# Attention by blocks of time, then two feed-forward layers: scores six steps ahead instead of five, the block solve's transfers earlier, and the layer 1 weights split at the end of attention

**Trace summary.** How to read it: one execution, slowest core, us unless ns; L and a number is a source line. 1 busy time by engine, 2 the same in 40 slices (tenths; PEclk the granted TensorE clock), 3 DMA queues, 4 the chain that set the end, 5 groups by cost and what they waited for, 6 DMA issues and landing times.

```text
span 1115.5 us, 32945 instructions
## 1 busy us (share of the span) xinstructions
PE 947.0 (85%) x14112; PEld 897.9 (80%) x14112; DVE 636.5 (57%) x1088; ACT 428.9 (38%) x878; POOL 244.0 (22%) x475
## 2 busy tenths in 40 slices
PE   3259879679669669687689999999999999999997
PEld 3158768668568559687689999999999999999987
DVE  7437567448447447245664746647565565655644
ACT  2114343335235234222553534435344353543433
POOL 5864264245355255200000000000000000000000
PEclk9679899889789789889699999999999999999999
DMA  7245434534634533433400000000000000000000
GB/s 254 65 87 119 104 80 113 138 78 120 146 76 105 139 90 78 99 104 104 135 24 24 1 24 2 25 24 0 24 0 24 17 6 24 0 24 0 14 13 12
DMA packets 144210, 70.17 MB, mean 63 GB/s; under 512 B 119980, under 2 KB 129324, under 8 KB 144092
## 3 DMA queue, kind: packets, MB, share of 16 engines
q1 hardware_dynamic: 141980, 68.29, 24.1%
q10 hardware_dynamic: 2112, 0.13, 0.1%
HBM read 48.74 MB, written 19.66 MB: 61 GB/s over the span
## 4 chain that ended last, share of the span: by engine, by line
PE 53%; POOL 16%; DMA 12%; SPq 10%; issue 5%; DVE 3%; ACT 1%; ACTq 0%; POOLq 0%; DVEq 0%
POOL s_x L727 6%; PE acc L952 6%; POOL s_t L725 5%; PE acc L953 5%; PE acc L954 5%; DMA l_scr<-lb 5%; PE bank L952 5%; PE bank L954 5%; PE bank L953 5%; PE mid L952 4%; PE mid L954 4%; PE mid L953 4%; SPq L219 4%; DMA d_scr<-s_x 3%; POOL al L703 3%
## 5 line engine op out<-in xcount | busy, mean ns | idle before, releaser
L1182 POOL TENSOR_TENSOR stats<-stats 128x1 f32<-128x1 f32 x24 | 13.2, 551 | 565.7 <-DVE stats L1264 565.7
L1286 DVE SCALAR_TENSOR_TENSOR stage<-mid,slope 128x512 f32<-128x512 f32 x96 | 66.4, 692 | 110.1 <-ACT slope L1128 110.1
L952 PE MATMUL acc<-wo_h,act_h 128*128 128x320 f32 x384 | 122.4, 319 | 7.5 <-DVE act_l L1196 6.6
L1124 ACT ACTIVATE stage<-mid 128x512 f32<-128x512 f32 x96 | 57.3, 597 | 161.9 <-PE mid L1006 161.9
L953 PE MATMUL acc<-wo_h,act_l 128*128 128x320 f32 x384 | 119.3, 311 | 0.0
L954 PE MATMUL acc<-wo_l,act_h 128*128 128x320 f32 x384 | 119.2, 310 | 0.0
L323 PE MATMUL px<-dd,lb 64*64 64x64 f32 x768 | 38.1, 270 | 87.4 <-DMA dd<-d_scr 86.6
L952 PE MATMUL mid<-zT_h,w_h 128*128 128x256 f32 x384 | 108.5, 283 | 0.8 <-DVE zT_s L1196 0.8
L954 PE MATMUL mid<-zT_l,w_h 128*128 128x256 f32 x384 | 108.5, 283 | 0.0
L953 PE MATMUL mid<-zT_h,w_l 128*128 128x256 f32 x384 | 108.5, 283 | 0.0
L323 PEld LDWEIGHTS px<-dd,lb 64*64 64x64 f32 x768 | 34.9, 182 | 89.3 <-DMA dd<-d_scr 88.5
(11 more groups left out here) (136 smaller groups left out, 2490.8 us busy)
## 6 DMA issues: line engine op xcount, KB each, us to landing
wkb<-wkb_features_first SPq DMA_DIRECT2D x42, 242.5 KB
rvu<-rv_features_first SPq DMA_DIRECT2D x48, 160.0 KB
l_scr<-lb SPq DMA_DIRECT2D x24, 256.0 KB, 5.6
x_scr<-x SPq DMA_DIRECT2D x24, 256.0 KB, 4.6
sv<-v_time_first SPq DMA_DIRECT2D x48, 80.0 KB, 4.6
out<-y_sb SPq DMA_DIRECT2D x12, 320.0 KB, 2.3
al<-a_features_first SPq DMA_DIRECT2D x6, 512.0 KB
d_scr<-s_x SPq DMA_DIRECT2D x12, 256.0 KB, 2.2
```

Of the source, the lines that this page charges most:

```text
L952: pe.matmul(o, left[0], right[0], start=start, stop=False)
L1124: act.activation(neg[q % 2][:], mid[q % 2][:], ACT.Relu, scale=-1.0).then_inc(neg_ready, 1)
L1286: dve.scalar_tensor_tensor(out=act_f[q % 2][:], in0=mid[q % 2][:], scalar=0.0, in1=slope[q % 2][:], op0=ALU.max, op1=ALU.add).then_inc(act ...
```

**Timings so far.**

- time, median of 3 runs: 1119.46 us (1118.53 to 1119.67)
- profiled execution: 1117.3 us, span 1115.5 us
- TensorE matmul busy: 947.0 us (85%)
- VectorE, ScalarE, GpSimd busy: 636.5, 428.9, 244.0 us
- TensorE idle before `horner` (L323), for dd from DRAM: 86.6 us

**Task.**

```
y = zeros; state = zeros(B, H, 40, 40)                     # B 4, H 8, 768 steps in time
for t in range(768):
    y[t] = r[t] @ state
    Sa = einsum(state, a[t])                                # [B, H, 40]
    state = state * w[t][..., None] - outer(Sa, b[t]) + outer(v[t], k[t])
x = y as [3072, 320]
h = x @ w_in                                                # 320 -> 1024
s = h * softmax(h);  n = (s - mean(s)) / sqrt(var(s) + 1e-6) * g_ln
z = n @ w_out                                               # 1024 -> 320
h = z @ w2_in                                               # 320 -> 2048
out = (max(h, 0) + alpha * min(h, 0)) @ w2_out              # 2048 -> 320
```

**Change tried.**

`AHEAD` goes from 5 to 6, with rings one longer (prod, kbn, al). All scores now read `a_bd`, filled by ScalarE, and the transfers of a and wkb bring only the rows in use, onto cleared buffers. The first solve runs on VectorE, the others on GpSimd at even steps instead of odd ones. SyncE writes the inverse (`d_write`), sends the next pair's block (`l_write`) and reads the inverse (`d_read`) at the end of odd steps, and `l_read` moves to even steps. The layer 1 weights stay whole in `w1_raw` from steps 8 to 10 on; they are split behind steps 22 (ScalarE) and 23 (VectorE) into buffers that attention has left, and `w1_raw` then serves as slope, stage2 and soft0.

```diff
-    AHEAD = 5
+    AHEAD = 6
...
         def l_read(p):
-            wait(sp, solve_step, (p - 1) * SOLVE)
+            wait(sp, first_solve, SOLVE if p > 1 else 0)
+            wait(sp, solve_step, (p - 2) * SOLVE)
             sp.wait_ge(l_out[p % 2], use(p, 2, 32))
             lanes = l_scr[p].rearrange("l f x -> (l f x)").rearrange("(l x) -> l x", x=LANE)
             sp.dma_start(s_in[p % 2][:], lanes[:, 0:SB * T].rearrange("l (s t) -> l s t", t=T)[:, :, 0:SB])\
               .then_inc(l_back[p % 2], 16)
 
         def d_write(p):
-            sp.wait_ge(solve_step, (p + 1) * SOLVE)
+            if p == 0:
+                sp.wait_ge(first_solve, SOLVE)
+            else:
+                sp.wait_ge(solve_step, p * SOLVE)
             sp.dma_start(d_scr[p].rearrange("k l x -> l k x"),
                          s_x[:].rearrange("p k s t -> p k (s t)")).then_inc(d_out[p % 2], 16)
 
             load_a(1)
             sp.dma_start(masks[:], masks_in).then_inc(masks_loaded, 16)
             load_wkb(2)
-            for m in range(2, 6):
-                load_a(m)
+            load_a(2)
+            load_a(3)
+            load_wkb(3)
             l_write(0)
-            load_wkb(3)
+            load_a(4)
             l_read(0)
             load_wkb(4)
             for m in range(2):
                 load_v(m)
                 load_rv(m)
             l_write(1)
-            load_wkb(5)
-            l_read(1)
+            load_a(5)
             d_write(0)
             d_read(0, range(0, 2 * NB, 2))
+            l_read(1)
+            load_wkb(5)
+            load_a(6)
             load_wkb(6)
+            load_wkb(7)
+            d_write(1)
+            d_read(1)
+            l_write(2)
 
         def step(n):
-            if n % 2 == 0 and n + 2 < NG:
-                d_write((n + 2) // 2)
-            if n % 2 == 1 and n + 3 < NG:
-                l_read((n + 3) // 2)
-            if n + 6 < NG:
-                load_a(n + 6)
-            if n % 2 == 0 and n + 2 < NG:
-                d_read((n + 2) // 2)
             if n + 7 < NG:
-                load_wkb(n + 7)
+                load_a(n + 7)
+            if n % 2 == 0 and n + 4 < NG:
+                l_read((n + 4) // 2)
+            if n + 8 < NG:
+                load_wkb(n + 8)
             if n + 2 < NG:
                 load_v(n + 2)
             if n > 0:
                 save_y(n - 1)
             if n + 2 < NG:
                 load_rv(n + 2)
-            if n % 2 == 0 and n + 4 < NG:
-                l_write((n + 4) // 2)
+            if n % 2 == 1:
+                if n + 3 < NG:
+                    d_write((n + 3) // 2)
+                if n + 5 < NG:
+                    l_write((n + 5) // 2)
+                if n + 3 < NG:
+                    d_read((n + 3) // 2)
 
...
         def scores(m, piece):
 
             pe.wait_ge(kbT_ready, m + 1)
-            if m < 6:
-                pe.wait_ge(a_ready, 2 * m + 2)
-            else:
-                pe.wait_ge(a_bd_ready, 2 * (m - 6) + 2)
+            pe.wait_ge(a_bd_ready, 2 * m + 2)
             if m < AHEAD:
-                wait(pe, l_ready, 4 * (m - 2) + 4)
-                wait(pe, ka_ready, 4 * (m - 2) + 4)
+                before = m - 2 if m < AHEAD - 1 else m - 1
+                wait(pe, l_ready, 4 * before + 4)
+                wait(pe, ka_ready, 4 * before + 4)
             else:
                 pe.wait_ge(kbn_ready, 2 * m - 1 + piece)
-            left, banks = al[m] if m < 6 else a_bd, score_banks(m)
+            banks = score_banks(m)
             for i in range(4):
                 h = piece * 4 + i
                 for slot in range(2):
-                    ins = pe.matmul(banks[HR[slot], h * P:(h + 1) * P], kbT[m % 3][:, h, slot], left[:, :, h],
+                    ins = pe.matmul(banks[HR[slot], h * P:(h + 1) * P], kbT[m % 3][:, h, slot], a_bd[:, :, h],
...
         def prologue():
             pe.wait_ge(masks_loaded, 16)
-            for m in range(AHEAD):
+            for m in range(AHEAD - 1):
                 scores(m, 0)
                 scores(m, 1)
-                if m < AHEAD - 1:
-                    turn_kb(m)
-            horner(0, 0)
+                turn_kb(m)
+            for stage in range(4):
+                horner(0, stage)
+            scores(AHEAD - 1, 0)
+            scores(AHEAD - 1, 1)
+            right_side(0)
             turn_kb(AHEAD - 1)
-            for stage in range(1, 4):
-                horner(0, stage)
-            right_side(0)
 
...
+        def solve_first():
+
+            done = [0]
+
+            def link(ins):
+                ins.then_inc(first_solve, 1)
+                done[0] += 1
+                dve.wait_ge(first_solve, done[0])
+
+            rows = s_in[0]
+            dve.wait_ge(l_back[0], 16)
+            link(dve.tensor_copy(s_x[:, 0].rearrange("p a b -> p (a b)"), unit))
+            for s in range(SB - 1):
+                n_t, n_j = SB - 1 - s, s + 1
+                coef = rows[:, s, s + 1:].unsqueeze(2).to_broadcast([P, n_t, n_j])
+                row = s_x[:, 0, s, 0:n_j].unsqueeze(1).to_broadcast([P, n_t, n_j])
+                link(dve.tensor_tensor(s_t[:, 0:n_t, 0:n_j], coef, row, ALU.mult))
+                tgt = s_x[:, 0, s + 1:, 0:n_j]
+                link(dve.tensor_tensor(tgt, tgt, s_t[:, 0:n_t, 0:n_j], ALU.subtract))
+            link(dve.tensor_copy(s_x[:, 1], s_x[:, 0].rearrange("p a b -> p b a")))
 
         def front(m):
             scan(m)
             invert_products(m)
             scale_kb(m)
 
+        def mask_both(m):
+            mask_ka(m, 0)
+            mask_ka(m, 1)
+
         def prologue():
             dve.memset(seeds[:], 0.0).then_inc(seeds_set, 1)
             dve.wait_ge(seeds_set, 1)
             dve.memset(seeds[:, :, 0:1], 1.0).then_inc(seeds_set, 1)
+            dve.memset(al[0][:], 0.0).then_inc(al_set[0], 1)
+            dve.memset(a_bd[:], 0.0).then_inc(a_bd_set, 1)
+            dve.memset(al[1][:], 0.0).then_inc(al_set[1], 1)
+            dve.memset(pu[:], 0.0).then_inc(psum_set, 1)
+            dve.memset(py[:], 0.0).then_inc(psum_set, 1)
             dve.wait_ge(seeds_set, 2)
             front(0)
             front(1)
             dve.wait_ge(masks_loaded, 16)
-            for m in range(2, AHEAD):
-                mask_ka(m - 2, 0)
-                mask_ka(m - 2, 1)
-                front(m)
-            dve.memset(pu[:], 0.0).then_inc(psum_set, 1)
-            dve.memset(py[:], 0.0).then_inc(psum_set, 1)
-            for m in range(AHEAD - 2, AHEAD):
-                mask_ka(m, 0)
-                mask_ka(m, 1)
+            mask_both(0)
+            front(2)
+            mask_both(1)
+            front(3)
+            solve_first()
+            mask_both(2)
+            mask_both(3)
+            front(4)
             take_horner(0, 0)
             scan(5)
             take_horner(0, 1)
             take_horner(0, 2)
             scale_kb(5)
             take_horner(0, 3)
+            mask_both(4)
             scan(6)
+            mask_both(5)
...
+            if n == 0:
+                invert_products(AHEAD)
+                scale_kb(AHEAD)
+                scan(AHEAD + 1)
...
+            spread_a(0)
+            for m in range(AHEAD - 1):
+                if m == 0:
+                    spread_a(1)
                 copy_l(m, 0)
                 copy_l(m, 1)
-                if m < AHEAD - 1:
-                    take_kbn(m)
+                if 0 < m < AHEAD - 2:
+                    spread_a(m + 1)
+                take_kbn(m)
             d_read(0, range(1, 2 * NB, 2))
+            spread_a(AHEAD - 1)
+            copy_l(AHEAD - 1, 0)
+            copy_l(AHEAD - 1, 1)
             take_rhs(0)
...
+            def clear(z, sem):
+                pool.memset(z[:], 0.0).then_inc(sem, 1)
+
+            for z in wkb[1:]:
+                pool.memset(z[:, 0:NH * TP], 0.75).then_inc(wkb_set, 1)
+                pool.memset(z[:, NH * TP:], 0.0).then_inc(wkb_set, 1)
+            scale_a(0)
+            clear(al[2], al_set[2])
+            clear(al[3], al_set[3])
+            scale_a(1)
+            clear(al[4], al_set[4])
             for z in sv:
-                pool.memset(z[:], 0.0).then_inc(v_set, 1)
-            pool.wait_ge(v_set, 3)
-            scale_a(0)
-            scale_a(1)
-            pool.memset(dd[0][:], 0.0).then_inc(dd_set, 1)
-            pool.memset(rvu[0][:], 0.0).then_inc(rvu_set, 1)
-            pool.wait_ge(rvu_set, 1)
+                clear(z, v_set)
+            clear(rvu[0], rvu_set)
             scale_a(2)
+            clear(al[5], al_set[5])
+            clear(rvu[1], rvu_set)
+            clear(dd[0], dd_set)
             scale_a(3)
+            clear(al[6], al_set[6])
+            clear(rvu[2], rvu_set)
+            clear(dd[1], dd_set)
+            pool.wait_ge(rvu_set, 3)
+            pool.wait_ge(dd_set, 2)
+            for z in st:
+                clear(z, st_set)
+            for z in sn:
+                clear(z, sn_set)
```

(173 more changed lines are left out.)

30 lines of the change are left out of this document (13 added, 17 removed).

**Forecast.** The prediction took a loop through queues, with TensorE waiting for inverted blocks from DRAM, to bound the kernel between 120 and 480 us. Sum: 1119.5 - 80 (steps) - 12 (prologue) + 3 (late split) = 1030 us, range 1012 to 1052.

**Effect.** The kernel now needs 7.1% less time.

The changed kernel takes 1041.41 us (median of 4 runs, 1037.99 to 1043.87) against 1119.57 us: a ratio of 0.9293, 95% interval 0.9258 to 0.9329. The forecast was 1030 us, range 1012 to 1052.

A forecast was written before the change was run, and what follows sets the result against it.

The forecast's parts named there:

- What bound the kernel: Between 120 and 480 us a loop through queues: TensorE waits every second step for inverted blocks from DRAM, 76.6 us in all.
- What the change saves in the steps: In attention's steps, the 76.6 us of waits and some low clock go, a few new waits come: 80 us saved.
- The loop should no longer close on the path: In the steps, transfers and solve start a step earlier, inverse transfers a whole step before use, so the loop stops binding.
- The clock: In the steps, some of TensorE's low clock after waits goes (0.87 from 200 to 240 us, 0.97 early); within the 80 us.
- The prologue: Before the first step: first solve on VectorE, its input leaving sooner, about 12 us less, the extra scores included.
- The late split of the layer 1 weights: At the very end of attention, splitting these weights adds some 3 us ahead of the first layer.

**Why the prediction was right in sum, and where it was not.**

**What bound the kernel: right.** The forecast named a loop through the queues at every second step. It was there: one block solve's result was written, read, then the next block sent, read back and solved. From the end of one solve to the start of the next took 24.0 us and the solve 15.0, 39 us a pair (41.0 in the mean of eight), while TensorE needs some 29 to 31 us for two steps that don't wait. It waited 76.6 us for the inverse between 120 and 480 us.

**What the change saves in the steps: right (80 us forecast, 81.5 measured).** From the first step to the last chunk's right side it went from 431.2 to 349.6 us: the wait for the inverse fell from 76.9 us to nothing, TensorE's busy time by 19.6 us, and its other idle time grew by some 15 us. The main cause of the gain is that the next block is sent directly behind the write of the inverse, and the reads of the inverse come a step before their use. With the transfers and solves alone put back at their old steps, and everything else of the change kept, the kernel took 1127.45 us and TensorE waited 70.6 us again. These moves were put back together; what the block's earlier sending and the earlier reads are worth one by one is not shown. That five steps of look-ahead don't do is shown for two orders: with five, and the block put ahead of the inverse in SyncE's queue, it took 1138.78 us, since the inverse then waited for scores made late in the same step; with five and the block directly behind the reads, 1113.28 us. Other orders with five are open. The Trainium skill's page DMA: Bandwidth & Descriptors, in its rules for kernel authors, says to issue a transfer early and wait late; the trace agrees for the reads of the inverse, which are now issued by 212.0 us for a use at 222 us.

**"The loop should no longer close on the path": wrong, without cost to the sum.** The forecast took a whole step of room for granted. The loop is still closed: from one solve's end to the next one's start is 17.6 us and the solve takes 14.4, 32.0 us in this pair. In the mean of eight pairs it is 31.0 us, and two of TensorE's steps take 30.9 (98.44 to 345.54 us for sixteen). The loop was cut by 10 us in the mean, from 41.0, and so just meets TensorE's pace. With each solve made 9.8 us longer in the mean the pair took 9.0 us more and the kernel 1128.18 us, 87 us more, so hardly a microsecond a pair was to spare. The wait of TensorE then stood not at the inverse but at the scores (49.9 us), whose a is scaled behind the solve.

**The clock: right in direction.** TensorE's granted clock rose from 0.88 to 0.99 once the waits were gone, and its busy time for each matmul fell from 36.3 to 34.2 ns.

**The prologue: wrong (12 us less forecast, 2.2 us more measured).** The step that failed is that the scores of the sixth chunk were counted as included in the 12 us. The first solve did end earlier, at 41.75 us against 49.55, and TensorE got the blocks at 63.1 against 68.8 us. But from there to the first step took 17.8 us where it took 10.0: the scores of chunk 5 moved from step 0 into the prologue. In front of them TensorE waited 3.0 us for VectorE and they took 3.3 us; their a, scaled behind the second solve, was spread at 70.9 us, so it is the next limit and not the first one. With the reads of the first inverse issued earlier, the inverse product began 7.0 us sooner and the first step 1.1; TensorE waited 10.9 us for that a. With the scaling also put ahead of the solve, the first step came 7.7 us sooner, at 73.25 us, and still the time was 1039.23 us: at the first product of layer 1, 1.1 us of it was left. So a faster prologue by itself would hardly have shown in the time. What gives it back was not isolated; a wait of VectorE for wkb behind SyncE's queue (5.68 us in one step) is likely part of it, and from the third solve on the solves ended no earlier (111.4 against 110.8 us).

**The late split of the layer 1 weights: right (3 us forecast, 2.3 measured).** Timeline of the kernel after, ScalarE's high parts and VectorE's low parts:

```profile
432.06 2.95 ACT L1122 ACTIVATE w_h<-w_raw 128x1024 fp32r<-128x1024 f32 x3
...
438.79 3.48 DVE L1261 TENSOR_TENSOR w_l<-w_raw,w_h 128x1024 fp32r<-128x1024 f32 x3
```

The high parts delay a copy of ScalarE for TensorE (434.92 us), the low parts VectorE's last output (442.19 us). From chunk 23's right side to SyncE's first load of further weights it is 12.8 us, against 10.5; to TensorE's first product of layer 1 it is 11.8 us, against 9.2. No run isolates this term.

The terms as measured, -81.5 + 2.2 + 2.3 + 0.7, make the 76.3 us of the two spans. The forecast's 1030 us lacks the 14 us of the prologue and little else.

**What to carry to other kernels.**

A loop through a queue has a period of its own; add up its links, from the end of one round's work to the start of the next, and compare with what the busiest engine needs for the same stretch. Here starting the transfers earlier gained until the two were equal, and what then lengthened a link came through nearly whole. When look-ahead grows by a step, the start pays: ask what every engine does for the extra chunk there, and behind what it stands in that engine's program order. A wait that falls is not time saved: 45 us less of one wait went with 10 us less of the kernel where others took its place.

**What the runs showed of the hardware.**

The same two scalings of a on GpSimd took 2.4 us in most steps and 4.1 us in others, in one and the same trace (217.39 and 248.92 us, after). In the steps of the kernel before, nine of ten writes of the inverse landed 2.1 to 2.7 us after their issue (one took 4.1 us); such a write took 5.2 us with the block's write just ahead of it (216.93 us, in the kernel with five steps of look-ahead and the block ahead of the inverse). Of fixed costs the Trainium skill's page DMA: Bandwidth & Descriptors, in the section on the anatomy of one DMA, gives about 2.0 us, for transfers that GpSimd issues. SyncE issued these, so no run here shows that figure; the shortest of them took 2.1 us in all. The 32 dependent operations of a block solve took 8.9 us on VectorE (32.83 to 41.75 us) and 12.3 to 17.8 us on GpSimd (before and after).
